# First layers of experts 1 to 3 in seven half-size products a pair, sums of x kept in DRAM, y in a ring of two

## The edit

The first layer of experts 1 to 3 is done for two blocks of hidden units and one chunk at a time (`pair`), with two-by-two blocks of weights and x: seven products of 6 matmuls of 256 columns stand in for eight. Four of the seven need sums of weight blocks (`w_forms`, on VectorE, 12 operations a pair and expert) and sums of x blocks (`x_forms`, on VectorE during expert 0; `x_rows` in DRAM keeps the 7 forms of each chunk, and they are loaded into one of two slots for each chunk of each expert). ScalarE and VectorE combine the products (`pair_hi`, `pair_lo`). A raw weight piece may be overwritten only when its `w_forms` has run. `y_part` has two buffers in place of four, and `p` is loaded per chunk. GpSimd's additions to y stand between pieces 5 and 6 of the split, in place of behind piece 7. The last two `down` of a chunk move into the first pair of the next.

```diff
...
+        def form_block(use, form, part, dd):
+
+            tile, first = (x_all, use % 2 * XSPLIT + form * FORM)
+            if use % 2 == 1 and form >= FORMS - 2:
+                tile, first = form_tail, (form - FORMS + 2) * FORM
+            first += (2 * part + dd) * HC
+            return tile[:, first:first + HC]
+
...
+        def y_part_of(n, d):
+
+            if n == E_N * NC - 1 and d >= YR:
+                return c_all[:, (d - YR) * TC:(d - YR + 1) * TC]
+            return y_part[:, (DB * n + d) % YR, :]
+
...
+            for piece in range(FB + 2, (E_N + 1) * FB):
+                e, f = (piece - 2) // FB, (piece - 2) % FB
+                if 1 <= e < E_N:
+                    sp.wait_ge(w_step, w_forms_of(e, f // 2) + W_FORM)
+                piece_load(piece, piece % 2)
...
+                if e + 1 < E_N and f % 2 == 1:
+                    split_part(e, f, HC, HC, up_rounded, up_split)
+                else:
+                    split_part(e, f, 0, DM, up_rounded, up_split)
...
-                        for f in range(2, FB - 1):
+                        for f in range(2, FB - 2):
                             down_piece(e, f - 1, scaled)
                             up_piece(e, f)
-                        up_piece(e, FB - 1)
-                        down_piece(e, FB - 2, scaled)
-                        down_piece(e, FB - 1, scaled)
+                        down_piece(e, FB - 3, scaled)
                     if not (scaled and c == NC - 1):
                         add_y(e, c)
+                    if c == NC - 1:
+                        for f in (FB - 2, FB - 1):
+                            up_piece(e, f)
+                            down_piece(e, f, scaled)
...
+            def load_p(n):
+
+                if n >= 1:
+                    act.wait_ge(y_scaled, 4 + DB * n)
+                    act.dma_start(p_now[:], p_row(n)).then_inc(p_loaded, 16)
+
+            def load_forms(use):
+
+                if use >= (E_N - 1) * NC:
+                    return
+                if use < 2:
+                    act.wait_ge(h_full, FB * (use + 2))
+                else:
+                    act.wait_ge(form_full, EVENTS * (FB // 2) * (use - 1))
+                act.wait_ge(forms_out[use % NC], 16 * 6)
+                for r in range(2):
+                    act.wait_ge(stage_out[r], 16 * (use % NC + 1))
+                split, base = (FORMS - 2) * FORM, use % 2 * XSPLIT
+                rest = form_tail[:] if use % 2 else x_all[:, split:XSPLIT]
+                act.dma_start(f32(x_all[:, base:base + split]), x_rows[use % NC, :, 0:split]).then_inc(slot_in[use % 2], 16)
+                act.dma_start(f32(rest), x_rows[use % NC, :, split:]).then_inc(slot_in[use % 2], 16)
+
...
+            def pair_hi(n, q, p):
+
+                even, odd = 2 * p, 2 * p + 1
+                act.wait_ge(form_full, EVENTS * q + 1)
+                act.wait_ge(g_lo_done, FB * n + even + 3)
+                act.activation(c_even[:, HC:TC], bank[:, p % 2, 0:HC], ACT.Copy).then_inc(u1_done, 1)
+                act.wait_ge(form_full, EVENTS * q + 3)
+                act.wait_ge(c12_done, 1 + q)
+                act.activation(u2, bank[:, p % 2, 0:HC], ACT.Copy).then_inc(u2_done, 1)
+                act.wait_ge(g_lo_done, FB * n + even + 4)
+                act.activation(c_odd, bank[:, 3, 0:HC], ACT.Copy).then_inc(w5_done, 1)
+                act.wait_ge(c22_done, q + 1)
+                act.wait_ge(g_used, FB * n + odd + 1)
+                act.activation(g_hi[:, odd % 4, HC:TC], c_odd, ACT.Relu)
+                act.wait_ge(c12_done, 1 + q + 1)
+                act.activation(g_hi[:, even % 4, :], c_even, ACT.Relu).then_inc(g_hi_done, 1)
+                act.wait_ge(form_full, EVENTS * q + 6)
+                act.activation(g_hi[:, odd % 4, 0:HC], bank[:, p % 2, 0:HC], ACT.Relu).then_inc(g_hi_done, 1)
+
+            for c in range(NC):
+                hidden_hi(c)
+            for e in range(1, E_N):
+                for c in range(NC):
+                    for p in range(FB // 2):
+                        pair_hi(NC * e + c, pair_of(e, c, p), p)
+                        if p == 0:
+                            load_forms(NC * (e - 1) + c + 1)
+                        if p == 1:
+                            load_p(NC * e + c)
 
...
+            def scale_y(n, d):
+                dve.wait_ge(g_used, 4 + FB * n + FB)
+                dve.wait_ge(p_loaded, 16 * (n + 1))
+                if n < E_N * NC - 1 or d < YR:
+                    dve.wait_ge(y_added, DB * n + d + 1 + 4 - YR)
+                dve.tensor_tensor(y_part_of(n, d), bank[:, Y0 + d, :], p_now[:],
+                                  ALU.mult).then_inc(y_scaled, 1)
+
...
+            def w_forms(e, p):
+
+                base = w_forms_of(e, p)
+                a11, a12, a21, a22 = (w_raw[r][:, k * HC:(k + 1) * HC] for r in range(2) for k in range(2))
+                s1 = [w_block(w, 2 * p + 1, 0) for w in (w_hi, w_lo)]
+                s2, s3, s4 = ([s[:, p, form, :] for s in (s_hi, s_lo)] for form in range(3))
+                a, b, d = form_a[:], form_b[:], form_c[:]
+                for r in range(2):
+                    dve.wait_ge(w_in_sem[r], 16 * (FB // 2) * e + 16 * (p + 1))
+                if e == 1:
+                    dve.wait_ge(h_full, FB * (NC - 1) + 2 * p + 2)
+                    for r in range(2):
+                        dve.wait_ge(stage_out[r], 16 * NC)
+                else:
+                    dve.wait_ge(form_full, EVENTS * (pair_of(e - 1, NC - 1, p) + 1))
+                if base:
+                    dve.wait_ge(w_step, base)
+                dve.tensor_tensor(a, a21, a22, ALU.add).then_inc(w_step, 1)
+                dve.tensor_tensor(d, a11, a21, ALU.subtract).then_inc(w_step, 1)
+                dve.wait_ge(w_step, base + 1)
+                dve.tensor_tensor(b, a, a11, ALU.subtract).then_inc(w_step, 1)
+                dve.tensor_copy(s1[0], a).then_inc(w_step, 1)
+                dve.wait_ge(w_step, base + 2)
+                dve.tensor_copy(s3[0], d).then_inc(w_step, 1)
+                dve.wait_ge(w_step, base + 3)
+                dve.tensor_copy(s2[0], b).then_inc(w_step, 1)
+                dve.wait_ge(w_step, base + 4)
+                dve.tensor_tensor(s1[1], a, f32(s1[0]), ALU.subtract).then_inc(w_step, 1)
+                dve.wait_ge(w_step, base + 5)
+                dve.tensor_tensor(s3[1], d, f32(s3[0]), ALU.subtract).then_inc(w_step, 1)
+                dve.wait_ge(w_step, base + 7)
+                dve.tensor_tensor(a, a12, b, ALU.subtract).then_inc(w_step, 1)
+                dve.tensor_tensor(s2[1], b, f32(s2[0]), ALU.subtract).then_inc(w_step, 1)
+                dve.wait_ge(w_step, base + 9)
+                dve.tensor_copy(s4[0], a).then_inc(w_step, 1)
+                dve.wait_ge(w_step, base + 11)
+                dve.tensor_tensor(s4[1], a, f32(s4[0]), ALU.subtract).then_inc(w_step, 1)
+
+            def pair_lo(n, q, p):
+
+                even, odd = 2 * p, 2 * p + 1
+                first = p == 0
+                dve.wait_ge(form_full, EVENTS * q + 2)
+                dve.wait_ge(u1_done, q + 1)
+                dve.tensor_tensor(c_even[:, 0:HC], bank[:, 2, 0:HC], c_even[:, HC:TC], ALU.add).then_inc(c11_done, 1)
+                dve.wait_ge(form_full, EVENTS * q + 4)
+                dve.wait_ge(w5_done, q + 1)
+                dve.tensor_tensor(c_odd, bank[:, p % 2, 0:HC], c_odd, ALU.add).then_inc(c22_done, 1)
+                if first:
+                    scale_y(n - 1, 0)
+                dve.wait_ge(form_full, EVENTS * q + 5)
+                dve.wait_ge(u2_done, q + 1)
+                dve.wait_ge(c11_done, q + 2)
+                dve.tensor_tensor(c_even[:, HC:TC], bank[:, 3, 0:HC], u2, ALU.add).then_inc(c12_done, 1)
+                if first:
+                    scale_y(n - 1, 1)
+                dve.wait_ge(g_hi_done, FB * n + even + 1)
+                dve.scalar_tensor_tensor(out=g_lo[:, even % 4, :], in0=c_even, scalar=0.0, in1=f32(g_hi[:, even % 4, :]),
+                                         op0=ALU.max, op1=ALU.subtract).then_inc(g_lo_done, 1)
+                if first:
+                    scale_y(n - 1, 2)
+                dve.wait_ge(g_hi_done, FB * n + odd + 1)
+                dve.scalar_tensor_tensor(out=g_lo[:, odd % 4, HC:TC], in0=c_odd, scalar=0.0,
+                                         in1=f32(g_hi[:, odd % 4, HC:TC]), op0=ALU.max, op1=ALU.subtract)
+                dve.scalar_tensor_tensor(out=g_lo[:, odd % 4, 0:HC], in0=bank[:, p % 2, 0:HC], scalar=0.0,
+                                         in1=f32(g_hi[:, odd % 4, 0:HC]), op0=ALU.max, op1=ALU.subtract).then_inc(g_lo_done, 1)
+                if first:
+                    scale_y(n - 1, 3)
+
+            for c in range(NC):
                 for f in range(FB):
-                    dve.wait_ge(g_hi_done, FB * n + f + 1)
-                    dve.scalar_tensor_tensor(out=g_lo[:, f % 4, :], in0=bank[:, f % 4, :], scalar=0.0,
```

(227 more changed lines are left out.)

66 lines of the change are left out of this document (45 added, 21 removed).

## The program it belongs to

```python
# x: 1536 tokens x 512, w1: 4 x 512 x 1024, w2: 4 x 1024 x 512
def _moe_ref(x, domain_probs, w1, w2):
    p = domain_probs / (domain_probs.sum(-1, keepdims=True) + 1e-09)
    out = np.zeros((N, D), dtype=np.float32)
    for e in range(E):
        h = np.maximum(x @ w1[e], 0.0)
        out += p[:, e:e + 1] * (h @ w2[e])
    return out
```

## The kernel as it stood

| What | Value |
|---|---|
| median of 3 runs | 904.18 us |
| the profiled execution's own time, and its span | 905.02 us, 902.9 us |
| busy: TensorE matmul, VectorE, ScalarE, GpSimd | 892.9, 379.1, 286.5, 370.6 us |
| share of TensorE in the chain that ended last | 95% |
| granted clock of TensorE, all 40 slices | 9 tenths or more |
| `pt_lo` (VectorE, 384 columns) | 549 ns each |
| load of one weight piece, 512 KB, issue to landing | 3.4 us (median of 40) |

### One profiled run, no edit

One profiled execution on the slowest core, in us unless ns is written; L12 is line 12 of the kernel. 1 busy time (PEld: TensorE's weight loads), 2 busy tenths in 40 slices (PEclk: granted clock), 3 DMA queues, 4 the chain that ended last, 5 costly groups with the idle time before them and its releaser, 6 DMA issues.

```text
span 902.9 us, 12973 instructions
## 1 busy us (share of the span) xinstructions
PE 892.9 (99%) x4440; PEld 768.4 (85%) x4440; DVE 379.1 (42%) x736; ACT 286.5 (32%) x589; POOL 370.6 (41%) x366
## 2 busy tenths in 40 slices
PE   8999999999999999999999999999999999999998
PEld 7999999999888888888888888888888888888886
DVE  6988898889412121212120212112121212855563
ACT  5888888788311111111110101010111111332232
POOL 7377664663572046602066402076320288411110
PEclk9999999999999999999999999999999999999999
DMA  6776667853340002200012100012100022000001
GB/s 198 170 204 174 170 186 198 198 131 90 92 187 0 0 18 98 70 0 0 0 35 104 47 0 0 0 49 90 46 0 0 0 70 70 12 23 12 23 24 47
DMA packets 25162, 64.05 MB, mean 71 GB/s; under 512 B 5440, under 2 KB 7616, under 8 KB 25000
## 3 DMA queue, kind: packets, MB, share of 16 engines
q1 hardware_dynamic: 23064, 58.53, 22.6%
q10 hardware_dynamic: 2064, 5.11, 2.3%
HBM read 36.80 MB, written 3.31 MB: 44 GB/s over the span
## 4 chain that ended last, share of the span: by engine, by line
PE 95%; DVE 1%; DMA 1%; POOL 1%; ACT 0%; SPq 0%; issue 0%; POOLq 0%; DVEq 0%; ACTq 0%
PE bank L1094 10%; PE bank L1107 10%; PE bank L1096 10%; PE bank L1109 10%; PE bank L1095 10%; PE bank L1108 10%; PE bank L1047 7%; PE bank L1024 6%; PE bank L1035 6%; PE bank L1127 2%; PE bank L1129 2%; PE bank L1161 2%; PE bank L1128 2%; PE bank L1159 2%; PE bank L1160 2%; PE bank L1008 2%
## 5 line engine op out<-in xcount | busy, mean ns | idle before, releaser
L901 DVE SCALAR_TENSOR_TENSOR g_lo<-bank,g_hi 128x512 fp32r<-128x512 f32 x96 | 66.4, 691 | 342.8 <-ACT g_hi L730 342.8
L730 ACT ACTIVATE g_hi<-bank 128x512 fp32r<-128x512 f32 x96 | 57.4, 598 | 456.9 <-PE bank L1096 456.9
L561 POOL TENSOR_TENSOR y_acc<-y_acc,y_part 128x512 f32<-128x512 f32 x48 | 60.9, 1303 | 270.2 <-DVE y_part L907 270.2
L838 DVE TENSOR_TENSOR pt_lo<-bank,pt_hi 128x384 fp32r<-128x384 f32 x192 | 97.3, 549 | 2.3 <-ACT pt_hi L665 2.3
L831 DVE TENSOR_SCALAR_CACHE_REDUCE masked<-bank 128x768 f32<-128x768 f32 x96 | 91.6, 956 | 15.2 <-PE bank L1024 8.7
L665 ACT ACTIVATE pt_hi<-bank 128x384 fp32r<-128x384 f32 x192 | 84.2, 491 | 28.8 <-PE bank L1035 28.8
L656 ACT ACTIVATE prob<-masked,row_min 128x768 f32<-128x768 f32 x96 | 90.1, 939 | 9.4 <-issue 5.4
L1035 PE MATMUL bank<-ident,prob 128*128 128x128 f32 x576 | 79.3, 272 | 1.4 <-DVE pt_lo L838 1.2
L1094 PE MATMUL bank<-x_hi,wa_hi 128*128 x192 | 74.8, 390 | 0.0
L1096 PE MATMUL bank<-x_hi,wa_lo 128*128 x192 | 74.7, 389 | 0.0
L1107 PE MATMUL bank<-g_hi,wa_hi 128*128 128x512 f32 x192 | 74.7, 389 | 0.0
(11 more groups left out here) (148 smaller groups left out, 1693.6 us busy)
## 6 DMA issues: line engine op xcount, KB each, us to landing
w_raw<-weights_in SPq DMA_DIRECT2D x40, 512.0 KB, 3.4
q_hihi<-q_hi SPq DMA_DIRECT2D x30, 192.0 KB, 3.9
k_raw<-k_t SPq DMA_DIRECT2D x8, 384.0 KB, 5.5
v_raw<-v_in SPq DMA_DIRECT2D x8, 384.0 KB, 5.0
rec_wide<-rec_rows SPq DMA_DIRECT2D x16, 192.0 KB, 3.4
p_all<-p_rows SPq DMA_DIRECT2D x1, 3072.0 KB, 10.7
out<-o_buf SPq DMA_DIRECT2D x12, 256.0 KB, 2.0
k_himask<-k_hi SPq DMA_DIRECT2D x15, 192.0 KB, 4.6
```

Source lines behind the costliest of these rows:

```text
L838: dve.tensor_tensor(pt_lo[:, m % PT, :], turned(m), f32(pt_hi[:, m % PT, :]), ALU.subtract).then_inc(pt_lo_done, 1)
```

## Expected

The prediction took TensorE to bound the kernel where the change acts. From 904.2 us it took 13.9 us of saved matmul time and added 17 us of waits, giving about 907 us, range 896 to 916.

## Measured

New time over old: 1.0381, so slower.

The kernel with the change takes 936.78 us (median of 6 runs, 934.31 to 939.94); beside it the kernel before took 904.04 us. The ratio on record is 1.0381, 95% interval 1.0364 to 1.0397: 3.8% slower (the quotient of the two medians alone is 1.036). I forecast 907 us, and 916 us at most.

A forecast was written before the change was run, and what follows sets the result against it.

The forecast's parts named there:

- TensorE's saving: First layer of experts 1 to 3: 864 matmuls (195.3 us) replaced by 1512 smaller ones (181.4 us), saving 13.9 us.
- The wait for a y buffer: Between experts, VectorE's third scaling waits for GpSimd's first addition, about 20 us after the sixth product; TensorE wants it at 15.4.
- That the other work mostly fits: Added VectorE sums, ScalarE copies and 3.7 MB of forms per chunk by DMA mostly fit in a pair's 10.5 us.
- The end of expert 3: After the last changed expert, TensorE was forecast to lose about 1 us.
- the three steps between experts: At each change of expert, weight sums, loads, splits and y additions cost TensorE about 6.5 us, the first about 3.

## Looking back

### Why the prediction was wrong

The main cause of the slowdown: between two experts TensorE waits for the sums of weight blocks that VectorE has to form, directly or through the loads and splits that wait for them, and behind the longer waits it runs at its lower clock for a while. With those sums cut to 8 columns and all else kept, the kernel took 906.41 us, 1.0048 times the kernel before in place of 1.0381: that is 30 us less on a kernel of 902 us, of the 34 us that the change costs there. The two longest of these waits came about because the sums ran beside GpSimd's additions and splits and took 10.1 us where they take 3.6 us alone: with one set of sums in each of two steps moved to where GpSimd rests, the kernel took 924.79 us, 12 us less. How much of the other 18 us is such stretching and how much the length of the sums themselves, no run separates.

The account of the time from the first layer of expert 0 to the second half of the last block's weights (525.1 us before, 555.5 us after, so 30.4 us more): -14.4 us of matmul work, +31.0 us of waits, and +10.7 us of matmuls at the low clock, added up from the distance of their starts; that makes 27.3 us, and 3.1 us stay unassigned. Another 2.3 us of slow matmuls lie right behind this stretch, 12.9 us in all (10.7 and 2.3, rounded). The experts of the kernel before lie between 235.6 and 757.7 us, and not between about 390 and 840 us as I had written; the window from 420 to 560 us that I read lies inside them either way.

- **TensorE's saving: right.** I put it at 13.9 us, with 120 ns for a matmul of 256 columns and 226 ns for one of 512. The matmuls of the new kernel start 0.12 us apart, and 522.1 us for the 2304 matmuls before (235.6 to 757.7 us) are 0.2266 us each: 864 x 0.2266 - 1512 x 0.12 = 14.4 us. A pair lasts 10.5 us, as forecast. An eighth less arithmetic was worth 7% of those matmuls' 195.8 us.

- **The wait for a y buffer: right in place and size.** I had TensorE stop 15.4 us after the last chunk's sixth product, for 5 us, because GpSimd splits two weight pieces before it adds to y. It stopped there for 3.9 us in each of the steps to experts 2 and 3, and for 9.4 us in all with the step to expert 1. But it isn't a cost that can be taken away by itself. With the additions put ahead of the splits this wait vanished, TensorE's wait for VectorE grew from 15.8 to 25.9 us, and the kernel took 932.23 us, 4 us less at most. The splits had moved beside the third of the four sets of weight sums, and these then took 10.1 us too.

- **That the other work mostly fits: the step that failed.** An expert's weights take four sets of twelve sums: two run in the last chunk of the expert before, two in its own first chunk. I priced a sum of 256 columns at 0.41 us, from VectorE's rows on other tiles, and looked only at the second set and what follows it. For VectorE alone the price was high enough (0.41 us, and 0.28 us for a copy; twelve, overlapping a little, 3.6 us). Beside GpSimd single operations took up to 1.51 us. The first set, which I had left out, ran right behind the scaling of y, when GpSimd adds and splits: 10.1 us, and TensorE waited 4.6 us for the banks that VectorE had not yet read, in each of two steps. With this set moved to the next pair, where GpSimd waits for a load, it took 3.6 us and the kernel 924.79 us, 12 us less. The rows that I read (549 ns for 384 columns, 691 ns for 512) are operations with one operand out of PSUM (the banks that TensorE writes); in the kernel after, the scaling of y, which reads PSUM too, still takes 0.68 us at any time. That VectorE and GpSimd can hold each other up is in the Trainium skill, "SBUF — State Buffer", section "SBUF: two separate sides": a VectorE operation with two SBUF inputs, or in a mode with two ports, and a GpSimd operation take one pair of ports in turn, each for the whole of its instruction. The traces agree: an operation of 8 columns took 0.15 us or 1.22 us, and GpSimd's operations on 512 columns take 1.3 us.

- **The clock: missing from the sum, the second step that failed.** Behind the gaps of 3.9 us and more, and behind one of two of 2.3 us, matmuls started nearly twice as far apart (0.21 us in place of 0.12 us with 256 columns): that is the lower of the engine's two levels, 1.2 GHz; the granted clock of four 10 us stretches with such gaps was 0.67 to 0.89, where it was 1.00 throughout the experts before. Behind the gap of 4.6 us at 469 us this lasted until 476.8 us. With 200 matmuls of no use put into the gaps the granted clock stayed at 1.00, the time lost in this way fell from 12.9 to 2.0 us, and the kernel took 929.51 us, 7 us less, though it did more work. I had counted a wait as its length alone; here every 10 us of it cost 4 us more on average. The Trainium skill, "TensorE: Matmul & The Clock Gate", section "Part 1: The HAM clock gate", says that the slow clock is the resting state and that activity releases it; the run with the filled gaps agrees.

- **The end of expert 3: mis-sized.** I allowed 1 us, and it was 5.8 us (and some 2 us at the low clock). GpSimd was busy for 30.8 of the 33 us up to there and never caught up: it splits the first half of piece 7 for the last block only behind the second half of piece 6. The wait stayed at 5.8 us in the run with small sums, so it has nothing to do with them. An order of the splits as in the kernel before was not tried.

In sum I forecast 17 us of waits, 16 in the three steps between experts and 1 at the end of expert 3. There were 31.0 us. Without the two gaps of 4.6 us behind the first set of sums the three steps cost 16.0 us (4.3, 5.4 and 6.2, against 3, 6.5 and 6.5 forecast), so that part of the reasoning held. What the sum lacked is those two gaps, 9.2 us, 4.8 us at the end of expert 3, and 12.9 us of slow clock.

### What to carry to other kernels

When work goes to an engine that looks idle, ask who else is running in that very stretch, and take durations from rows with the same operands in the same company; a share of busy time says nothing of either. In a kernel where one engine is busy all the time, a saving of 14 us can't pay for many short waits, since the longer ones are paid twice, in their length and in the slow matmuls after them. A wait that moves to another engine when its cause is taken away is a sign that two engines compete, and then moving the work in time can be worth more (12 us here) than changing the order of one of them (4 us at most).

### What the runs showed of the hardware

- VectorE's operations between tiles in SBUF took 0.41 us (256 columns, two inputs) with GpSimd at rest and up to 1.51 us beside it; an operation of 8 columns 0.15 or 1.22 us. Operations that read one input from PSUM (`y_part`, 0.68 us; `c_all`, 0.41 us) weren't longer beside it.
- After a gap of 4.6 us TensorE's matmuls of 256 columns started 0.21 us apart, until 2.9 us after the gap in one case and 5.3 us in the other; with work in the gap they started 0.12 us apart at once.
